# Two passes of gated layers behind an attention scan: x combined ahead of the weights, and the output stored in fewer, longer pieces

### Which function is being tuned?

```python
# B, H, S, D = 4, 8, 768, 48; float32 throughout
def _attn_ref(r, k, v, w, u):
    state = zeros((B, H, D, D))
    for t in range(S):
        cur = einsum('bhd,bhe->bhde', u[None] * k[:, :, t], v[:, :, t])
        y[:, :, t] = einsum('bhd,bhde->bhe', r[:, :, t], state + cur)
        state = w[:, :, t, :, None] * state + einsum('bhd,bhe->bhde', k[:, :, t], v[:, :, t])
    return y

x = attn_out.transpose(0, 2, 1, 3).reshape(3072, 384)
h = x @ moe_w_in                     # 384 -> 2048
x = (h * clip(h + 3, 0, 6) / 6) @ moe_w_out      # 2048 -> 384
h = x @ moe2_w_in
out = (h * (1 / (1 + exp(-h)))) @ moe2_w_out
```

### What does the change do?

GpSimd makes x's combinations and the first three low parts of x before the first combinations of the weights. Two of the x casts on ScalarE move from tile 5 to tile 6. The columns of the second w_out are dealt anew when its chunks are split (`every_third` reads them, `by_blocks` places them), so that the four 32-row groups of a bank hold output features that lie apart by three; the transposes write every third element, and the store of a step is made of 4 DMAs of 384-byte pieces, each once all three banks are turned, in place of 12 DMAs of 128-byte pieces, each group of four once its bank is turned. Of the very last step's 4 stores, two are issued by ScalarE.

```diff
--- before.py
+++ after.py
@@ -142,10 +142,16 @@
         rk_prods = [a[0:KROWS, :].rearrange("p (i t) -> p i t", i=PAIRS)
                     for a in (tmp[:, tmp_words - PAIRS * C:tmp_words], keys_tok[1][:, :])]
         turned = tmp[:, tmp_words - PAIRS * C:tmp_words].rearrange("p (i t) -> p i t", i=PAIRS)
-        out_blocks = [x2[:, t * SLOT:(t + 1) * SLOT].rearrange("p (m t) -> p m t", m=KT) for t in range(2)]
+        out_blocks = [x2[:, t * SLOT:(t + 1) * SLOT].rearrange("p (y i m) -> p y i m", i=Q, m=KT) for t in range(2)]
         stage1 = [x2[:, i * CHUNK:(i + 1) * CHUNK] for i in range(STAGE1)] + [unit_in[:, 0:CHUNK]]
         stage2 = [x2[:, 0:SLOT], x2[:, 2 * SLOT:3 * SLOT]]
         mixed_w = [x2[:, SLOT + i * 6 * P:SLOT + (i + 1) * 6 * P] for i in range(2)]
+
+        def block_rows(c, a):
+            return out[c:c + 1].rearrange("o (x j) b d -> (o j) b x d", j=Q)[:, :, :, a * KT * Q:(a + 1) * KT * Q]
+
+        def block_parts(c, a):
+            return out_blocks[c % 2][a * Q:a * Q + Q, :, :, :].rearrange("j (b x) i m -> j b x (i m)", b=B)
 
         def unit_views(u):
             rk = u[0:KROWS, 0:2 * PAIRS * C].rearrange("p (x i t) -> p x i t", x=2, i=PAIRS)
@@ -320,6 +326,12 @@
         def split(i):
             return wlo_done, i + 1
 
+        def every_third(a, i):
+            return a if i < CHUNKS or i % 2 == 0 else a.rearrange("p (j c m) -> p j m c", j=4, m=KT)
+
+        def by_blocks(a, i):
+            return a if i < CHUNKS or i % 2 == 0 else a.rearrange("p (j m c) -> p j m c", j=4, m=KT)
+
         def raw_view(i):
             return stage1[raw_slot(i)] if i < CHUNKS else stage2[raw_slot(i)]
 
@@ -336,7 +348,7 @@
 
         LAST_WHI_SLOTS = {7: 0, 9: 1, 11: 2, 13: 3}
         GROUP_WHI = {1: (4,), 2: (5, 6), 4: (7,)}
-        LAST_X_SLOTS = {4: FIRST_ORDER[0:3], 5: FIRST_ORDER[3:7]}
+        LAST_X_SLOTS = {4: FIRST_ORDER[0:3], 5: FIRST_ORDER[3:5], 6: FIRST_ORDER[5:7]}
         LATE_X = FIRST_ORDER[7:]
         FILLED_BEHIND = {0: LATER_ORDER[0:1], 1: LATER_ORDER[1:4], 2: LATER_ORDER[4:6], 3: LATER_ORDER[6:8], 4: LATER_ORDER[8:10]}
 
@@ -459,13 +471,10 @@
             def load_x2(c):
                 sp.dma_start(x2[:, (2 + c % 2) * SLOT:(3 + c % 2) * SLOT], x2_saved[c]).then_inc(x2_back, 16)
 
-            def store_blocks(c):
-                to = out[c:c + 1].rearrange("o (x j) b d -> (o j) b x d", j=Q)
-                for m in range(KT):
-                    sp.wait_ge(turned_out, KT * c + m + 1)
-                    for a in range(P // Q):
-                        sp.dma_start(to[:, :, :, m * P + a * Q:m * P + a * Q + Q],
-                                     out_blocks[c % 2][a * Q:a * Q + Q, m, :].rearrange("j (b x i) -> j b x i", b=B, i=Q)).then_inc(stored, 16)
+            def store_blocks(c, which=range(STORES)):
+                sp.wait_ge(turned_out, KT * (c + 1))
+                for a in which:
+                    sp.dma_start(block_rows(c, a), block_parts(c, a)).then_inc(stored, 16)
 
             first_decays_load(0)
             first_features_load(0)
@@ -539,9 +548,10 @@
             sp.wait_ge(x_low, 2 * OPERANDS)
             load_x2(4)
             load_x2(5)
-            for c in range(2, STEPS):
+            for c in range(2, STEPS - 1):
                 store_blocks(c)
-            sp.wait_ge(stored, 16 * (1 + KT * STORES * STEPS))
+            store_blocks(STEPS - 1, range(0, STORES // 2))
+            sp.wait_ge(stored, 16 * (1 + STORES * STEPS))
 
 
         @block.gpsimd
@@ -666,7 +676,7 @@
                 x1b = x2_slot(3, 0)
                 pool.wait_ge(x2_back, 32 * (s + 1))
                 if s > 0:
-                    pool.wait_ge(stored, 16 * (1 + 2 * KT * STORES * (s - 1)))
+                    pool.wait_ge(stored, 16 * (1 + 2 * STORES * (s - 1)))
                 nc.gpsimd.tensor_tensor(x_raw(s, X1D), x1b, x_raw(s, X1A), ALU.subtract).then_inc(x_mixed, 1)
                 pool.wait_ge(x_mixed, 5 * s + 1)
                 nc.gpsimd.tensor_tensor(x_raw(s, X2M), x_raw(s, X2B), x_raw(s, X1D), ALU.subtract).then_inc(x_mixed, 1)
@@ -680,9 +690,11 @@
                 high = x_operand(x_hi, mixed_x_hi, o)
                 nc.gpsimd.tensor_tensor(x_operand(x_lo, mixed_x_lo, o), x_raw(s, o), high.bitcast(f32), ALU.subtract).then_inc(x_low, 1)
 
+            x2_mixed(0)
+            for o in FIRST_ORDER[0:3]:
+                x2_low(0, o)
             weights_mixed(0)
-            x2_mixed(0)
-            for o in FIRST_ORDER[0:7]:
+            for o in FIRST_ORDER[3:7]:
                 x2_low(0, o)
             weights_mixed(1)
             for o in LATE_X:
@@ -726,7 +738,7 @@
                     act.wait_ge(hidden_full if q % 2 == 0 else summed, last)
                     if q % 2 == 0:
                         act.wait_ge(w_mixed, 2 * q + 4)
-                nc.scalar.copy(w_chunk(w_hi, i), raw_view(i)).then_inc(whi_done, 1)
+                nc.scalar.copy(by_blocks(w_chunk(w_hi, i), i), every_third(raw_view(i), i)).then_inc(whi_done, 1)
 
             def mixed_whi(i):
                 k = (i - CHUNKS) // 2
@@ -963,6 +975,9 @@
                 group(G)
             for i in (2, 3):
                 final_ghi(i)
+            act.wait_ge(turned_out, KT * STEPS)
+            for a in range(STORES // 2, STORES):
+                nc.scalar.dma_start(block_rows(STEPS - 1, a), block_parts(STEPS - 1, a)).then_inc(stored, 16)
 
 
         @block.vector
@@ -982,7 +997,7 @@
 
             def wlo(i):
                 dve.wait_ge(whi_done, i + 1)
-                nc.vector.tensor_tensor(w_chunk(w_lo, i), raw_view(i), w_chunk(w_hi, i).bitcast(f32), ALU.subtract).then_inc(wlo_done, 1)
+                nc.vector.tensor_tensor(by_blocks(w_chunk(w_lo, i), i), every_third(raw_view(i), i), by_blocks(w_chunk(w_hi, i), i).bitcast(f32), ALU.subtract).then_inc(wlo_done, 1)
 
             def wlo_tiles(i, first, past, done):
                 part = slice(first * TILE_W, past * TILE_W)
@@ -1193,11 +1208,11 @@
                     dve.wait_ge(summed, gated_no(GROUPS * s + GROUPS - 1, 2 + t) + 1)
                     dve.wait_ge(x_low, OPERANDS * (s + 2))
                 else:
-                    dve.wait_ge(stored, 16 * (1 + 2 * KT * STORES * s))
+                    dve.wait_ge(stored, 16 * (1 + 2 * STORES * s))
                 for m in range(KT):
                     if s == SUPER - 1:
                         dve.wait_ge(block_summed, KT * t + m + 1)
-                    nc.vector.transpose(out_blocks[t][:, m, :], acc2[t][m][:, :]).then_inc(turned_out, 1)
+                    nc.vector.transpose(out_blocks[t][:, :, :, m], acc2[t][m][:, :].rearrange("p (y i) -> p y i", i=Q)).then_inc(turned_out, 1)
 
             def group(G):
                 s, q = G // GROUPS, G % GROUPS
```

### What did one profiled run look like?

The page is one execution under the profiler, slowest core; times in us unless marked ns, Lnnn a source line. Parts: engine busy times, 40 slices in busy tenths (PEclk is TensorE's granted clock), DMA queues, the critical chain, the costliest instruction groups (busy, mean ns, idle before and its releaser), DMA issues.

```text
span 884.3 us, 14928 instructions
## 1 busy us (share of the span) xinstructions
PE 861.3 (97%) x5731; PEld 706.3 (80%) x5731; DVE 570.8 (65%) x930; ACT 341.2 (39%) x582; POOL 215.4 (24%) x242
## 2 busy tenths in 40 slices
PE   9999999999999999999889999999999999999993
PEld 7888888888888888888768888888888888888882
DVE  8899578766676576553245675756655548655453
ACT  6743332333323333333255644335333344433330
POOL 2253243323332232330450310306030014000000
PEclk9999999999999999999989999999999999999997
DMA  9655345434363432311123120100500001200004
GB/s 274 185 155 149 94 133 139 106 71 130 84 153 91 98 92 58 95 49 73 71 72 102 42 72 1 72 0 1 122 22 1 0 1 24 48 0 1 1 1 71
DMA packets 101676, 65.32 MB, mean 74 GB/s; under 512 B 74384, under 2 KB 90608, under 8 KB 101616
## 3 DMA queue, kind: packets, MB, share of 16 engines
q1 hardware_dynamic: 100752, 59.78, 25.9%
q10 hardware_dynamic: 864, 4.72, 1.4%
HBM read 50.85 MB, written 13.63 MB: 73 GB/s over the span
## 4 chain that ended last, share of the span: by engine, by line
PE 95%; POOL 1%; DMA 1%; DVE 0%; ACT 0%; issue 0%; ACTq 0%; DVEq 0%; POOLq 0%
PE bank L1280 7%; PE bank L1261 7%; PE bank L1281 7%; PE bank L1284 7%; PE bank L1525 7%; PE bank L1526 7%; PE bank L1524 7%; PE bank L1262 7%; PE bank L1263 7%; PE bank L1503 7%; PE bank L1505 7%; PE bank L1504 7%; PE bank L1318 2%; PE bank L1337 2%; PE bank L1348 1%; PE bank L1326 1%
## 5 line engine op out<-in xcount | busy, mean ns | idle before, releaser
L715 ACT CAST g_hi<-g 128x512 fp32r<-128x512 f32 x190 | 118.0, 621 | 243.5 <-PE bank L1284 110.8
L981 DVE TENSOR_TENSOR g_lo<-g,g_hi 128x512 fp32r<-128x512 f32 x190 | 148.8, 784 | 91.4 <-ACT g_hi L715 91.1
L976 DVE SCALAR_TENSOR_TENSOR g<-g,bank 128x512 f32<-128x512 f32 x96 | 65.9, 686 | 120.2 <-ACT g L707 119.2
L1280 PE MATMUL bank<-g_hi,w_hi 128*128 128x512 f32 x288 | 113.8, 395 | 6.8 <-DVE g_lo L981 6.8
L707 ACT ACTIVATE g<-bank,half 128x512 f32<-128x512 f32 x96 | 66.1, 689 | 130.7 <-PE bank L1263 130.1
L1281 PE MATMUL bank<-g_lo,w_hi 128*128 128x512 f32 x288 | 112.7, 391 | 0.0
L1284 PE MATMUL bank<-g_hi,w_lo 128*128 128x512 f32 x288 | 112.6, 391 | 0.0
L1261 PE MATMUL bank<-x_hi,w_hi 128*128 128x512 f32 (+1 forms) x282 | 111.8, 397 | 0.0
L1262 PE MATMUL bank<-x_lo,w_hi 128*128 128x512 f32 (+1 forms) x282 | 110.0, 390 | 0.0
L1263 PE MATMUL bank<-x_hi,w_lo 128*128 128x512 f32 (+1 forms) x282 | 109.8, 390 | 0.0
L1525 PE MATMUL bank<-g_lo,w_hi 128*128 128x512 f32 x279 | 108.8, 390 | 0.0
(11 more groups left out here) (198 smaller groups left out, 1436.2 us busy)
## 6 DMA issues: line engine op xcount, KB each, us to landing
x<-w SPq DMA_DIRECT2D x15, 768.0 KB, 4.2
unit_in<-rk_fm SPq DMA_DIRECT2D x21, 448.0 KB, 4.6
unit_in<-rkv_tm SPq DMA_DIRECT2D x20, 288.0 KB, 4.7
unit_in<-rkv_tm SPq DMA_DIRECT2D x40, 144.0 KB, 4.6
unit_in<-w_fm SPq DMA_DIRECT2D x22, 226.2 KB, 4.7
x_saved<-x ACTq DMA_DIRECT2D x6, 768.0 KB, 5.5
x<-x_saved SPq DMA_DIRECT2D x6, 768.0 KB, 5.8
out<-x SPq DMA_DIRECT2D x72, 64.0 KB, 2.2
```

The source lines that it names most:

```text
L715: nc.scalar.copy(g_hi[:, p, :], g[:, p, :]).then_inc(ghi_done, 1)
L981: nc.vector.tensor_tensor(g_lo[:, p, :], g[:, p, :], g_hi[:, p, :].bitcast(f32), ALU.subtract).then_inc(glo_done, 1)
L1280: nc.tensor.matmul(acc[m][:, :], wh, gh, start=j == 0, stop=False)
```

### What were the times without the change?

| | us |
|---|---|
| median of 3 runs | 886.4 (886.29 to 887.27) |
| the profiled execution | 886.02 |
| its span, first to last instruction | 884.3 |
| TensorE matmuls busy | 861.3 (97%) |
| VectorE busy | 570.8 (65%) |
| ScalarE busy | 341.2 (39%) |
| GpSimd busy | 215.4 (24%) |
| mean granted clock of TensorE | 0.990 |

### What happened to the run time?

Change in run time: -1.6%.

| | before | after |
|---|---|---|
| median, us | 886.82 (886.29 to 887.27) | 872.50 (872.21 to 872.65) |
| ratio | | 0.9838 (95% interval 0.9821 to 0.9855) |
| profiled execution, us | 886.02 | 872.38 |
| its span, us | 884.3 | 870.7 |
| mean granted clock | 0.990 | 0.997 |

What follows compares the result with a forecast made beforehand. TensorE, busy 97% of the span, was taken to bound the kernel, so only its hole and the tail counted: 886.4 - 8.6 - 8.6 = 869.2 us, with a range of 866.5 to 873.0.

Steps and rivals of the forecast that it cites:

- The hole: TensorE's 6.82 us wait at 439.6 to 446.5 goes with GpSimd's x combinations first; worth 6.9 + 1.7 = 8.6 us.
- Its second price, the clock: After the pause, at 0.50 clock in 444 to 448, eight matmuls spread over 3.5 us instead of 1.8; worth 1.7 us.
- Strided work under TensorE: Transposes, weight casts and subtractions at every third element may cost some tenths in the tail, nothing under TensorE's work.
- The tail, what it was: Behind the last transpose, 13.3 us, nearly all of it 24 stores issued one after another at 0.67 us.
- The tail, what it became: Behind the last transpose, 1.3 us of issue, then 768 KB landing in 3 to 5.5 us; taken as 4.7, gain 8.6.
- The rival that was named: Strided casts, subtractions and transposes several times as long; TensorE waits and loses clock, about 889 us; slower given 0.03.

### Why was the prediction right in its direction and its two causes, and 3.3 us too low?

The measured 872.5 us lie 3.3 above the forecast of 869.2, inside its range. The main cause of the gain is one hole of TensorE in the last step of the first pass, worth 8.67 us. The second is the tail of stores behind the last transpose, which fell from 13.3 to 5.8 us. Against them stand 2.4 us that new strided instructions cost.

- **The hole (forecast 8.6 us; right, 8.67).** The reasoning was that GpSimd, which waited for weights and made x's combinations behind them, kept ScalarE at an x cast for 8.4 us and so kept the gate of a tile, and TensorE, waiting. In the kernel after, x's combinations run from 420.65 to 428.0, the cast at 434.12 waits for nothing, and the matmuls from there on start 8.67 us earlier. With the weights put first again and all else changed, the 6.8 us wait returned and the kernel took 882.3 us; with the new order and the later x casts, but the old stores, it took 877.55. The later place of two x casts did not by itself remove the wait; whether the new order needs it is not shown.
- **Its second price, the clock (forecast 1.7 us; right).** From 442.9 us, inside the pause, to 449.8 TensorE was granted 0.50 of its clock, that is 1.2 GHz; in the changed kernel it was granted 2.4 GHz right through. The first matmul behind the pause starts 6.98 us earlier in the kernel after, and 8.67 less 6.98 leaves 1.7 for the slow matmuls behind it. With the weights first again the low clock lasted longer behind the same wait, and about 1 us more was lost: the price of a pause is not only its length.
- **Strided work under TensorE (forecast: nothing; this step failed, 2.4 us).** The prediction allowed some tenths in the tail and nothing elsewhere. But ScalarE's casts that read every third element took 2.25 us instead of 1.48, VectorE's subtractions that read so 2.24 to 2.26 instead of 1.75 (at the first such chunk 2.39 instead of 2.29), and transposes that write every third element 0.79 to 0.87 instead of 0.67 to 0.72. Each of these engines works through one fixed program, with the gates and residues (the low parts) of the next tiles behind the strided instruction, and TensorE waits for those. With the columns dealt in the input's layout, so that casts and subtractions read straight, the losses of 0.7 and 0.43 us at 461 and 525 us went and the kernel took 871.43 us. The losses of 0.57 and 0.49 us at 623 and 750 us stayed there. The timeline gives them to the transposes: each group of three lets VectorE's next instruction begin 0.30 us later, and two groups stand ahead of the wait at 623 us. With the old transposes and the old stores these losses were gone. The stores were not put back by themselves, so that their share is read from the timeline alone. That VectorE and ScalarE are idle a third and more of the span said nothing about these places. The Trainium skill, in "SBUF — State Buffer", section "Door 1: The DMA port swizzle", has SBUF lines of 16 bytes and a penalty for each access that moves on to another line; with a step of 12 bytes three accesses in four do, and the measured +52% of the cast and +28% of the subtraction agree with a penalty. The same passage of the Trainium skill counts a stride of up to 4 fp32 as free; the stride of 3 here was not, and the measurement decides.
- **The tail, what it was (right).** The reading was that 24 stores issued one after another at 0.67 us made the 13.3 us behind the last transpose. With the old 128-byte pieces, but six of the stores issued by ScalarE, the tail fell from 13.4 to 9.4 us, 6 x 0.67, and the kernel from 877.55 to 873.57 us. The Trainium skill, in "DMA: Bandwidth & Descriptors", section "Rules for kernel authors", says that spreading DMAs over engines saves only the sequencers' issue time; here that was what limited, and the trace agrees.
- **The tail, what it became (forecast 4.7 us; 1.1 us too small, 5.8).** The issuing of the last four stores took 1.65 us instead of 1.3, as ScalarE's two took 0.82 us each, and what was left to land took 4.2 us instead of 3.4. All four of them wait for all three banks, and eight stores of 192 KB come within 5 us: the DMA engines were 0.95 and 0.93 busy in the stretches 864 to 866 and 866 to 868 and moved 192 GB/s over the last 6 us, against 89 GB/s and half busy with the old stores on one queue. So the issuing no longer filled the tail. That the data did is the likely reading and not shown, as no run varied the bytes or the pieces of the new tail; of the new stores the quickest landed 2.7 us after its issue began, the last one 4.5. The last transpose, 0.86 us instead of 0.72, adds 0.14 ahead of this tail.

The forecast gain in the span was 8.6 + 8.6 = 17.2 us; the strided work took 2.4 of it, the tail 1.1, the longer last transpose 0.1, and 13.6 came. The medians lie 14.3 apart; the profiled execution of before took 886.02 us, 0.8 less than its median. The rival that was named, strided forms several times as long and a slower kernel, was right in kind but not in size: +52% at the most.

### What carries over to other kernels?

Where a helper engine works in a fixed order, put first what its data allow first, and look at the busiest engine's few waits rather than at shares of busy time: one wait of 6.8 us in 884 was worth 8.7. Before trading layout for longer store pieces, price the strided instructions where they stand in the programs of the engines that feed the bottleneck, and move the permutation to the input's layout if that is free: it brought back 1.1 us of the 2.4. A tail of many small stores is first a matter of how many issues one queue makes; splitting those over a second queue brought 4.0 us with no other change. The longer pieces in fewer stores shortened the tail by a further 3.6 us (9.4 to 5.8), but their strided work took 2.4 back, and the kernel gained only 1.1 by them (873.57 to 872.50): of the 5.05 us that the new stores brought in all, 877.55 to 872.50, the second queue alone gives 4.0.

### What did the hardware show that was not expected?

- A read of fp32 with a step of 12 bytes cost ScalarE's cast of 128x1536 0.77 us (2.25 against 1.48) and VectorE's subtraction, with one of its two inputs so read, 0.49 us (2.24 against 1.75, at three of four chunks; the first was already slow before). 32x32 block transposes of 128x512 that write with that step took 0.79 to 0.87 us against 0.67 to 0.72.
- Pieces of three times the length took twice the time of a DMA engine: by the DMA views of the tails, 0.511 x 16 x 15.5 us / 11060 = 11.5 ns for each packet of 128 bytes on one queue, and 0.755 x 16 x 6.2 us / 3210 = 23 ns for each of 384 bytes on two (0.755 is the sum of the two queues' shares). It is not the second queue: in the kernel after, 2036 packets of one queue took 28.1% of 16 engines' time in the 11 us from 607, 24 ns each.
- Behind nearly the same pause the low clock lasted 6.8 us in the trace of before and 10.2 us in the run with the weights first again, as the recorded changes of the granted clock have it.
